# A chunked gated-linear-attention, routed-experts and feed-forward kernel: four passes with noughts over the first result bank instead of three

## The edit

The loop that multiplies noughts into `yt_ps` makes four passes over the four pairs' columns instead of three. Only the very first product of the first pass starts the bank anew; all others add noughts.

```diff
             pe.wait_ge(s_cst, CST0)
-            for n in range(3):
+            for n in range(4):
                 for p in range(NP):
                     T.matmul(yt_ps[0:R, p * C:(p + 1) * C], one_at_gap[:, 0:R], one_at_gap[:, 0:C], start=(n == 0 and p == 0), stop=False)
             pe.wait_ge(s_cst, CST_FIRST)
```

## What the kernel has to compute

```python
def _attn_ref(q, k, v, alpha):            # (4, 8, 768, 48) each
    state = np.zeros((B, H, D, D))
    for t in range(S):
        state = alpha[:, :, t, :, None] * state + np.einsum('bhd,bhe->bhde', k[:, :, t], v[:, :, t])
        y[:, :, t] = np.einsum('bhd,bhde->bhe', q[:, :, t], state)

def _moe_ref(x, w_gate, w1, w2):          # x (3072, 384), 8 experts, 1024 wide
    ...                                   # greedy assignment by sorted logits
    for e in range(E):
        h = np.maximum(x[mask] @ w1[e], 0.0)
        out[mask] = h @ w2[e]

def _moe2_ref(x, w_in, w_out):            # 384 -> 2048 -> 384
    r = np.maximum(x @ w_in, 0.0)
    return (r * r) @ w_out
```

## Where the time went without the edit

| | |
|---|---|
| time, median of 3 runs | 870.21 us (868.82 to 870.27) |
| the profiled execution | 866.88 us |
| its span | 865.2 us |
| TensorE busy | 833.9 us (96%) |
| VectorE busy | 584.7 us (68%) |
| ScalarE busy | 320.4 us (37%) |
| GpSimd busy | 122.0 us (14%) |
| granted TensorE clock, mean | 0.986 of full |

### One profiled run, no edit

The page is one execution under the profiler, slowest core; times in us unless marked ns, Lnnn a source line. Parts: engine busy times, 40 slices in busy tenths (PEclk is TensorE's granted clock), DMA queues, the critical chain, the costliest instruction groups (busy, mean ns, idle before and its releaser), DMA issues.

```text
span 865.2 us, 19193 instructions
## 1 busy us (share of the span) xinstructions
PE 833.9 (96%) x7103; PEld 777.8 (90%) x7103; DVE 584.7 (68%) x1414; ACT 320.4 (37%) x654; POOL 122.0 (14%) x139
## 2 busy tenths in 40 slices
PE   7999998898999999999999999999999999999995
PEld 6888885478999999999999999999999999999995
DVE  8899975677687568756875687568656853662331
ACT  3455455541226132513351335133412442262332
POOL 6755430020011001100110011001100110001001
PEclk7999999999999999999999999999999999999998
DMA  6777736050022003300230033003200320230000
GB/s 180 225 225 209 197 125 238 2 174 1 2 101 92 9 0 100 100 0 0 100 100 0 0 100 100 0 5 106 89 0 25 99 76 1 75 101 28 1 1 27
DMA packets 28301, 65.17 MB, mean 75 GB/s; under 512 B 5216, under 2 KB 11360, under 8 KB 28256
## 3 DMA queue, kind: packets, MB, share of 16 engines
q1 hardware_dynamic: 25184, 55.12, 20.3%
q0 software_dynamic: 3072, 9.44, 3.4%
HBM read 55.10 MB, written 9.44 MB: 75 GB/s over the span
## 4 chain that ended last, share of the span: by engine, by line
PE 81%; DVE 11%; issue 3%; ACT 2%; DMA 1%; POOL 0%; SPq 0%; DVEq 0%; ACTq 0%
PE bank L1091 15%; PE bank L1092 14%; PE bank L1093 14%; PE bank L1177 7%; PE bank L1178 6%; PE bank L1179 6%; PE bank L1053 4%; DVE hot L879 3%; PE bank L993 3%; PE bank L1199 2%; PE bank L1011 2%; PE bank L1031 2%; PE bank L976 1%; DVE sq_h L909 1%; PE bank L969 1%
## 5 line engine op out<-in xcount | busy, mean ns | idle before, releaser
L1091 PE MATMUL bank<-x_hi,wi_hi 128*128 128x384 f32 x384 | 132.0, 344 | 0.4 <-DVE x_lo L903 0.4
L1177 PE MATMUL bank<-wo_hi,h_hi 128*128 128x384 f32 x384 | 131.6, 343 | 0.0
L630 ACT CAST h_hi<-sq_h 128x384 fp32r<-128x384 f32 x128 | 65.8, 514 | 174.8 <-DVE sq_h L909 174.0
L1178 PE MATMUL bank<-wo_lo,h_hi 128*128 128x384 f32 x384 | 128.7, 335 | 0.0
L1093 PE MATMUL bank<-x_hi,wi_lo 128*128 128x384 f32 x384 | 128.6, 335 | 0.0
L1092 PE MATMUL bank<-x_lo,wi_hi 128*128 128x384 f32 x384 | 128.6, 335 | 0.0
L1179 PE MATMUL bank<-wo_hi,h_lo 128*128 128x384 f32 x384 | 128.6, 335 | 0.0
L909 DVE SCALAR_TENSOR_TENSOR sq_h<-bank,relu_h 128x384 f32<-128x384 f32 x128 | 71.1, 555 | 64.1 <-ACT relu_h L625 60.7
L922 DVE TENSOR_TENSOR h_lo<-sq_h,h_hi 128x384 fp32r<-128x384 f32 x128 | 71.5, 559 | 40.7 <-ACT h_hi L630 40.3
L617 ACT ACTIVATE h_hi<-bank 128x384 fp32r<-128x384 f32 x64 | 31.3, 492 | 156.2 <-PE bank L1093 156.2
L625 ACT ACTIVATE relu_h<-bank 128x384 f32<-128x384 f32 x128 | 62.5, 488 | 71.6 <-PE bank L1093 70.5
(11 more groups left out here) (179 smaller groups left out, 1606.2 us busy)
## 6 DMA issues: line engine op xcount, KB each, us to landing
raw<-in_w SPq DMA_DIRECT2D x48, 512.0 KB, 3.7
a_sb<-in_alpha SPq DMA_DIRECT2D x48, 96.8 KB, 2.7
k_sb<-in_k SPq DMA_DIRECT2D x48, 96.0 KB, 2.5
q_sb<-in_q SPq DMA_DIRECT2D x48, 96.0 KB, 2.5
v_sb<-in_v SPq DMA_DIRECT2D x24, 192.0 KB, 3.3
x_rows<-x_row SPq DMA_DIRECT2D x24, 192.0 KB, 3.2
staged<-in_w_out SPq DMA_DIRECT2D x6, 512.0 KB, 9.2
raw<-in_w_in SPq DMA_DIRECT2D x3, 512.0 KB, 7.2
```

Source lines behind the costliest of these rows:

```text
L630: sc.copy(h_hi[:, (FB1 + m) % NB, :], sq_h[:, m % 2, :]).then_inc(s_sqhi, 1)
L1091: T.matmul(ps, w_hi, m_hi_, start=start, stop=False)
L1177: T.matmul(ps, h_hi[:, o, toks], wo_hi[:, cols], start=(m == 0), stop=False)
L1178: T.matmul(ps, h_hi[:, o, toks], wo_lo[:, cols], start=False, stop=False)
```

## Measured

The kernel needs nearly the same time, 0.29% more.

Over 20 runs of each on the same chip, the kernel took 871.04 us (866.30 to 873.93) with four passes and 868.26 us (863.61 to 872.48) with three: 1.0029 times the time before, 95% interval 1.0015 to 1.0043. It is slower by 0.29%, and the medians lie 2.8 us apart.

The account below looks back on a forecast made before the run. Where the change acts, TensorE was not taken to bound the end, so the direct sum was nought. Clock outcomes were weighed: about 1.8 us gained, 869.7 us likeliest, 872.0 us if slower; forecast 869.6 us, range 867.4 to 871.2.

Parts of the forecast that it names:

- TensorE is idle before the first scores: Before the first score products TensorE idles 2.30 us, until VectorE scales q at 10.30 us; direct effect of the pass nought.
- A pass takes 1.82 us: Passes with noughts at the start: three end at 8.00 us, a fourth at 9.82 us, about 0.5 us before q.
- What changes is the clock: Idle time ahead of the clock's fall within 11 to 12 us is cut from 2.3 to about 0.5 us.
- Likeliest: the fall comes some microseconds later: First chunk gains about 0.5 us, most of the slow stretch stays: 869.7 us.
- If the clock never falls: Second chunk's products end sooner; VectorE gains only its idle 0.66 and 1.10 us, about 1.8 us in all.
- The strongest way to slower: Fall and return of the clock both move later, past 26 us into products that bind: 872.0 us; slower had chance 0.18.
- the term of 1.8 us: Past 26 us, 1.8 us of binding products at the half level comes 1.8 us later, giving 872.0 us.
- The most likely case: Whole kernel: time stays within 0.2%, chance 0.50; the clock's fall only some microseconds later was held likeliest, at 869.7 us.

## Afterwards

### Why the prediction was wrong: the clock fell into the third chunk, not into the second

**The main cause.** The fourth pass lies off the path and delays nothing itself: it ended 1.82 us before the first scores. As far as the traces show it, the cause is when TensorE's clock is at its full and at its half level (2.4 and 1.2 GHz) in the first 35 us. With three passes the profiled execution is at the half level from 11.5 to 25.2 us, mostly in the second chunk, and TensorE does not wait for that chunk's masks. With four passes it is at the full level from 17 to 24 us, runs ahead, waits 2.33 us for the second chunk's masks, and falls to the half level from 24 to 34 us. There its products set the pace: the third chunk took 9.40 us instead of 5.07, and the attention ended 3.4 us later. A second profiled execution with four passes, 872.43 us, had the same course, with 9.41 us for that chunk and the same end of the attention.

This accounts for 3.4 of the 5.4 us between the profiled executions. The other 2.1 us lie in the first round of the feed-forward layers, where the clock was at the half level from 201.5 to 208 us with four passes and not with three. How the 2.8 us between the medians divide is not shown.

What the runs say of this, by medians, each against the three-pass kernel on the same chip:

| kernel | median, us | ratio | 95% interval | runs over 870 us |
|---|---|---|---|---|
| three passes | 868.26, 867.91, 867.21 | | | 12 of 78 |
| four passes | 871.04 | 1.0029 | 1.0015 to 1.0043 | 13 of 20 |
| four passes, again | 868.67 | 1.0019 | 1.0003 to 1.0036 | 5 of 12 |
| fourth pass one column wide | 867.40 | 1.0004 | 0.9984 to 1.0023 | 2 of 12 |
| one pass | 867.02 | 0.9981 | 0.9964 to 0.9998 | 0 of 12 |
| six passes | 869.70 | 1.0022 | 1.0002 to 1.0043 | 6 of 12 |
| six passes, first two chunks' waits filled | 866.70 | 0.9983 | 0.9968 to 0.9997 | 0 of 12 |
| four passes, second chunk's wait filled | 868.64 | 1.0013 | 1.0001 to 1.0026 | 3 of 12 |

The three medians of three passes belong to three sets of runs: 868.26 us to the first row with four passes, 867.21 us to "four passes, again" and to the last row, 867.91 us to the others.

With the fourth pass made one column wide, which leaves the number of instructions as it is, no cost is measured. That speaks against the stream of instructions as the cause, though its interval still overlaps that of four passes. Less work than before (one pass), and more work with the waits filled, are both faster than three passes, and more work with the waits left is slower. So the products themselves are not what costs. The explanation that fits is a full clock that is lost again in a wait just ahead of work that binds; it is seen in both profiled executions with four passes. With six passes the profile shows the same fall, behind a wait of 2.58 us, but there the attention ended at 133.34 us against 133.50 us with three passes, and the whole surplus of that execution, 1.9 us, lies in the feed-forward layers. For six passes the explanation of the loss is therefore not shown.

**The level's course differs between executions.** The change makes executions over 870 us commoner rather than adding a fixed time. Three passes have it too: 4 of the 35 three-pass runs with the median of 867.91 us took 872.2 to 872.7 us at mean clocks of 0.980 to 0.982, like the profiled executions with four. Of the 32 runs with four passes 18 took over 870 us, and only 7 of these have such a mean clock. The other 11 have mean clocks of 0.984 to 0.988, about that of the profiled three-pass execution (0.986, 866.88 us). None of them was profiled, so where they lose their time stays open. The Trainium skill says in "TensorE: Matmul & The Clock Gate", section "Part 1: The HAM clock gate (the "warmup" mystery)", that the number of slow products at a kernel's start varies from run to run; these traces agree, as the same four passes took 5.86, 5.92 and 6.71 us in three executions, and the median product of the same six passes took 273 ns in one execution and 421 ns in another.

The steps of the prediction, one by one:

1. *TensorE is idle before the first scores, so the fourth pass delays nothing directly.* Right. The first scores started at 10.22 us, against 10.30 us with three passes.
2. *A pass takes 1.82 us, so the fourth ends at 9.82 us and the idle time shrinks from 2.3 to 0.5 us.* Wrong. The passes ended at 8.40 us and 1.82 us of idle time was left. The 1.82 us was a duration at the half level; the recorded clock of 1.00 in that stretch had been taken for the full one. The view of the passes' line, before, after and with six passes (minimum, median and maximum ns of one):

```profile
L1039 PE MATMUL bank<-one_at_gap x24: 421/421/553, 2.5 to 7.6; 112*112 112x128 f32 x24
```

```profile
L1039 PE MATMUL bank<-one_at_gap x32: 272/421/555, 2.5 to 8.1; 112*112 112x128 f32 x32
```

```profile
L1039 PE MATMUL bank<-one_at_gap x48: 272/273/556, 2.5 to 9.7; 112*112 112x128 f32 x48
```

   With three passes no product is under 421 ns; with four some take 272 ns, and with six at least half do. The kernel starts at the half level and rises during or after the passes. The same page and section of the Trainium skill say that the throttled state is the default and that activity releases it; these rows agree.
3. *What changes is the clock.* Right in that both traces with four passes have another course of the clock than the one with three. That it is the whole of the effect is not shown: a load also let VectorE go on 1.2 to 1.6 us later there (20.17 and 19.82 us against 18.58), which puts off the same masks.
4. *Likeliest: the fall comes some microseconds later, and the time stays within 0.2%.* This step failed. In both profiled executions with four passes the first fall came earlier, at 10.3 to 10.4 us instead of 11.5, the return came at 17 us instead of 25.2, and a second fall followed at 24 us. The time rose by 0.29%. Where a return would put TensorE ahead of VectorE again, and into a new wait, wasn't followed through. The course isn't fixed by the passes either: in a third execution, with four passes and the second chunk's wait filled, there was no fall at all up to 29 us.
5. *If the clock never falls, at most 1.8 us is gained.* Nothing measured goes beyond it: with six passes, the waits filled and no fall before the attention ended, the kernel took 1.2 us less than with three passes. That is another kernel, and no execution of the four-pass kernel without a fall was profiled.
6. *The strongest way to slower: the half level reaches products that bind, 1.8 us.* This is what the profiled executions show, by another way and in another size. Fall and return did not both move later; the first half level ended early and a second one came. And it reached a whole chunk, 9.40 - 5.07 = 4.3 us, less the 0.6 us by which TensorE came to it earlier, so the term of 1.8 us was sized too small. The most likely case, within 0.2% at 0.50, did not come, and slower by over 0.2% had only 0.18. That the measured 871.04 us lies inside the range of 867.4 to 871.2 us is luck: the range was built on 870.21 us for three passes, the median of 3 runs, and over 20 runs that kernel took 868.26 us. The forecast of 869.6 us was one of 0.6 us less; 2.8 us more were measured.

**What stays open.** Filling the second chunk's wait alone did not give the time back (868.64 us against 868.67 us with four passes alone). In its profiled execution, which had no fall at 10 us, the clock fell at 29 us, behind a wait of VectorE for a load. So it isn't shown that the wait in the second chunk alone brings about the loss of the median; that filling both chunks' waits together with the gap at the start removes it is (866.70 us, no run over 867.7 us). Which part of those fillings does so wasn't tried. Nor is it shown what part the later load has in TensorE's wait for the masks, or whether the passes make the half level in the feed-forward layers, 2.1 us in both profiled executions with four passes, commoner. Nor is it shown how often each course of the clock occurs with three and with four passes, as only one or two executions of each were profiled.

### What to carry to other kernels

Work added into an idle stretch of TensorE need not be free, as it can change when the clock is at its full level: ask where the engine, once faster, will wait next, and whether what follows that wait binds. Here one pass, and six with the waits filled, were faster than three, and four were slower. Where executions of one kernel take different courses, compare medians of many runs, for the time before as well: its median moved from 870.21 us over 3 runs to 868.26 us over 20. And trace a profiled difference to its places before giving it to the change: 2.1 of the 5.4 us here lie in a place where kernels that are no slower lose up to 2 us too.

### What the runs showed of the hardware that was not expected

- The granted clock that the profile records is 1.00 from the start of the kernel up to the first recorded fall, while products ran at the half level: with one pass, 16 score products took 2.08 us at 10.27 us and 1.16 us at 16.59 us, both at a recorded 1.00. The duration of one known product is the better gauge. The page "TensorE: Matmul & The Clock Gate" of the Trainium skill warns, in the same section, that the clock's events in a trace can't be fully trusted; these rows agree.
- The half level lasted for very different times while TensorE was busy throughout: from 24 to 34 us with four passes, and from 23.5 to 26.9 us with six.
- The load that the second chunk's mask stands behind let VectorE go on at 18.58 us with three passes, at 20.17 and 19.82 us with four, and at 20.12 us with the narrow fourth pass, which still had a span of 864.8 us. That arrival varies by over 1 us between executions and does not by itself decide the time. Nor does TensorE's wait need it to be late: with six passes VectorE went on at 19.01 us, and TensorE still waited 2.58 us.
